# Low parts of q and k behind the masks, their turn in mid-step

### What is the reference?

```python
def _attn_ref(q, k, v, tau):                     # q, k, v: (4, 8, 576, 64)
    scores = scale * np.matmul(q, k.transpose(0, 1, 3, 2))
    thresh = np.max(scores, axis=-1, keepdims=True) - tau
    scores = np.where(scores >= thresh, scores, -1000000000.0)
    scores = scores - np.max(scores, axis=-1, keepdims=True)
    attn = np.exp(scores)
    attn = attn / (np.sum(attn, axis=-1, keepdims=True) + 1e-09)
    return np.matmul(attn, v).astype(np.float32)
...
    x = _moe_ref(x=x, **moe_kwargs)              # 2304 tokens, 512 wide, 8 experts of 1024, top 1
    return _moe2_ref(x=x, **moe2_kwargs)         # 512 -> 2048 -> 512
```

### What was edited?

On VectorE the low split of a group is taken behind the masks of a unit instead of ahead of them, and one unit sooner. On TensorE the turn of a group moves from the end of a step to its middle, ahead of the turn of the probabilities. On ScalarE the high split goes ahead of the copies of the turned probabilities. No operation is added or removed.

```diff
@@ TensorE, pair(), step j @@
                     if not (static(n) and j < 3):
                         turn_out(*((n, j - 3) if j >= 3 else (n - 1, j + UNITS - 3)))
+                    job = group_of(n, j)
+                    if job and (n, j) != (0, 0):
+                        m, g = job
+                        pe.wait_ge(split_lo, GROUPS_PREP * m + g)
+                        if (n, j) == (0, 2):
+                            pe.wait_ge(setup_dve, 11)
+                        prep(m, m % 2, m // 2, g)
                     turn_probs(n, j, 0)
...
                     values_before(n, par, half, j)
                     if more and not is_tail(n, j):
                         turn_probs(n, j, 1)
-                    job = group_of(n, j)
-                    if job and (n, j) != (0, 0):
-                        m, g = job
-                        pe.wait_ge(split_lo, GROUPS_PREP * m + g)
-                        if (n, j) == (0, 2):
-                            pe.wait_ge(setup_dve, 11)
-                        prep(m, m % 2, m // 2, g)
@@ ScalarE, pair(), unit j @@
+                    job = group_of(*before(n, j)) if started else None
+                    if job and (n, j) != (0, 1):
+                        split(job[0], job[0] % 2, job[1])
                     if started:
                         copy_a(*before(n, j), (par + j - 1) % 2 if j else (1 - par) % 2)
                         copy_rest(*before(n, j), (par + j - 1) % 2 if j else (1 - par) % 2)
                     if not (static(n) and j < 2):
                         out_copy(*((n, j - 2) if j >= 2 else (n - 1, j + UNITS - 2)))
-                    job = group_of(*before(n, j)) if started else None
-                    if job and (n, j) != (0, 1):
-                        split(job[0], job[0] % 2, job[1])
@@ VectorE, pair(), unit j @@
-                    job = None if static(n) and j < MAIN else group_of(*before(*before(n, j)))
+                    job = None if static(n) and j < 2 else group_of(*before(n, j))
                     maxima(n, j, 0)
                     if not is_tail(n, j):
                         maxima(n, j, 1)
...
                     if not (static(n) and j < 4) and not late:
                         normalise(*((n, j - 4) if j >= 4 else (n - 1, j + UNITS - 4)))
-                    if job:
-                        split(job[0], job[0] % 2, job[1])
...
                     for h in heads_of(n, j):
                         mask(n, j, h)
                     if late:
                         normalise(n - 1, UNITS - 4)
...
                     if not (static(n) and j == 0):
                         inverse(*before(n, j))
+                    if job:
+                        split(job[0], job[0] % 2, job[1])
```

### Where does the old version spend its time?

The page is one execution under the profiler, slowest core; times in us unless marked ns, Lnnn a source line. Parts: engine busy times, 40 slices in busy tenths (PEclk is TensorE's granted clock), DMA queues, the critical chain, the costliest instruction groups (busy, mean ns, idle before and its releaser), DMA issues.

```text
span 1014.3 us, 19467 instructions
## 1 busy us (share of the span) xinstructions
PE 1002.7 (99%) x6541; PEld 882.8 (87%) x6542; DVE 528.1 (52%) x1206; ACT 390.8 (39%) x814; POOL 337.4 (33%) x446
## 2 busy tenths in 40 slices
PE   8999999999999999999999999999999999999997
PEld 7988998998988788888888889999899999998996
DVE  6888888888987422222212237544444444444442
ACT  5777777777767232222223223321121211111111
POOL 3333334222131789999954542010010100100101
PEclk9999999999999999999999999999999999999999
DMA  5866776776662555665563335000000000000000
GB/s 133 225 153 167 185 190 172 185 187 174 148 178 52 217 196 203 210 210 192 188 201 128 129 130 155 6 32 32 1 32 32 32 12 19 31 0 0 32 1 31
DMA packets 103744, 116.69 MB, mean 115 GB/s; under 512 B 70380, under 2 KB 70412, under 8 KB 103156
## 3 DMA queue, kind: packets, MB, share of 16 engines
q1 hardware_dynamic: 88404, 87.52, 31.5%
q10 hardware_dynamic: 11120, 13.97, 4.3%
q0 software_dynamic: 4144, 14.20, 3.9%
HBM read 68.53 MB, written 19.12 MB: 86 GB/s over the span
## 4 chain that ended last, share of the span: by engine, by line
PE 95%; POOL 2%; DVE 2%; issue 1%; DMA 0%; ACT 0%; POOLq 0%; SPq 0%; DVEq 0%; ACTq 0%
PE bank L790 82%; PE bank L793 13%; POOL ring L690 1%; DVE neg_max L1563 0%; POOL ring L688 0%; DMA qraw<-in_q 0%; DVE probs L1571 0%; POOLq L89 0%; DVE q_st L1588 0%; POOL x_sorted L731 0%; POOL out L783 0%; DVE k_both L1592 0%; ACT probs L1302 0%; DVE k_st L1592 0%; ACT o_row L1527 0%
## 5 line engine op out<-in xcount | busy, mean ns | idle before, releaser
L790 PE MATMUL bank<-x_hi,ring 128*128 128x384 f32 x768 | 210.5, 337 | 0.0
L790 PE MATMUL bank<-ring,g_hi 128*128 128x512 f32 x576 | 179.1, 392 | 0.0
L1504 ACT ACTIVATE g_hi<-act 128x384 fp32r<-128x384 f32 x96 | 50.4, 525 | 298.9 <-DVE act L1947 296.5
L690 POOL TENSOR_TENSOR ring<-stage,ring 128x2048 fp32r<-128x2048 f32 x32 | 147.2, 4600 | 4.8 <-POOL ring L688 0.2
L790 PEld LDWEIGHTS bank<-x_hi,ring 128*128 128x128 f32 x768 | 140.2, 188 | 3.5
L1944 DVE TENSOR_SCALAR neg<-bank,alpha_col 128x384 f32<-128x384 f32 x96 | 59.2, 617 | 150.8 <-PE bank L790 150.8
L790 PE MATMUL bank<-x_lo,ring 128*128 128x384 f32 x384 | 128.9, 336 | 0.0
L1563 DVE TENSOR_REDUCE neg_max<-bank 128x1 f32<-128x576 f32 x144 | 104.5, 753 | 40.9 <-PE bank L790 39.8
L1302 ACT ACTIVATE probs<-bank,neg_max 128x576 f32<-128x576 f32 x144 | 103.3, 741 | 51.5 <-DVE neg_max L1563 51.4
L790 PEld LDWEIGHTS bank<-ring,g_hi 128*128 128x128 f32 x576 | 106.8, 188 | 18.7 <-DVE g_lo L1895 0.3
L790 PE MATMUL bank<-k_st,q_st 128*128 128x288 f32 (+5 forms) x696 | 114.7, 306 | 0.8 <-DVE probs L1571 0.6
(11 more groups left out here) (204 smaller groups left out, 1406.2 us busy)
## 6 DMA issues: line engine op xcount, KB each, us to landing
stage<-in_moe_w SPq DMA_DIRECT2D x26, 1024.0 KB, 5.3
k_st<-k_both SPq DMA_DIRECT2D x60, 288.0 KB, 4.8
x_row<-x_sorted ACTq DMA_DIRECT2D x23, 296.0 KB, 3.2
stage<-in_moe_w SPq DMA_DIRECT2D x12, 512.0 KB, 5.8
y_sorted<-y_row ACTq DMA_DIRECT2D x21, 256.5 KB, 2.9
q_st<-q_hi SPq DMA_DIRECT2D x30, 160.0 KB, 2.8
q_st<-q_lo SPq DMA_DIRECT2D x30, 160.0 KB, 2.9
qraw<-in_q SPq DMA_DIRECT2D x16, 256.0 KB, 3.1
```

The source lines that it names most:

```text
L690: nc.gpsimd.tensor_tensor(lo, src, hi.bitcast(F32), ALU.subtract).then_inc(piece_lo, 2)
L790: return nc.tensor.matmul(dst, lhsT, rhs, start=start, stop=stop)
L1504: nc.scalar.activation(g_hi[f % 3][:, :], act2[f % 2][:, :], ACT.Copy).then_inc(g_hi_ready, 1)
```

### How fast was the old version?

| what | before |
|---|---|
| median of 3 runs | 1015.24 us |
| profiled execution, its own time | 1015.94 us |
| span of its profile | 1014.3 us |
| TensorE busy (matmul) | 1002.7 us, 99% |
| VectorE busy | 528.1 us, 52% |
| ScalarE busy | 390.8 us, 39% |
| GpSimd busy | 337.4 us, 33% |
| mean granted TensorE clock | 0.999 |
| chain that ended last, TensorE's share | 95% |

### Did it help?

The edit hardly moved the run time (-0.32%).

| | before | after |
|---|---|---|
| median | 1015.26 us (1014.88 to 1016.35, 6 runs) | 1011.86 us (1011.52 to 1013.92, 6 runs) |
| ratio, 95% interval | | 0.9968 (0.9955 to 0.9981) |
| profiled execution: its time, span | 1015.94, 1014.3 us | 1013.92, 1012.2 us |
| VectorE idle ahead of the maxima, waiting for TensorE, 20 to 335 us | 39.8 us, 47 times | 23.7 us, 45 times |
| VectorE idle ahead of the masks, waiting for ScalarE, 20 to 335 us | 0.9 us, 2 times | 13.4 us, 31 times |

The kernel became faster by 3.40 us, 0.33%. The matmul records fill TensorE both times (299.62 us before and 299.82 after, of the 300 from 20 to 320 us). What changed on VectorE is the place of its idle time: the low splits went into the idle time ahead of the maxima, and the masks, with no split ahead of them, now wait for the exponentials.

The account below looks back on a forecast made before the run. The prediction took TensorE to bound the attention stage; 0.25 us in each of 13 or 14 pairs gave 3.5 us, less up to 0.5 us in the opening, hence 1012.0 us, between 1008.0 and 1014.8.

Parts of the forecast that it names:

- TensorE bounds, and gains only where it waits on masks: Attention stage: TensorE works without a break except for short mask waits; the scores' weight loads wait 7.4 us in 41 waits.
- The splits of q and k cost nothing behind the masks: VectorE: both low splits fall into idle time ahead of the next maxima, such as 1.14 us, so they cost nothing.
- The high splits, ahead of the copies on ScalarE, cost nothing: ScalarE: the high splits go ahead of copies that have over a microsecond of slack.
- The split of k gives 0.3 us to the masks and not its 0.68: First unit of a pair: masks then wait for the exponentials, so the second mask ends about 0.3 us sooner, not 0.7.
- The tails push the maxima by 0.1 us and the masks still end 0.25 us sooner: Second unit of a pair: small splits delay the maxima about 0.1 us; masks, without 0.4 us before them, end 0.25 sooner.
- The rival: Second unit: small splits push the maxima 0.4 us, TensorE loses 0.15 us in 14 pairs, 1017.3 us; slower had chance 0.08.
- The sum: Attention pairs: TensorE wins 0.25 us in each of 13 or 14 pairs, 3.5 us, less up to 0.5 us in the opening.
- the opening term: Opening: the early turn on TensorE waits for the parameters to be placed, costing up to 0.5 us.
- The ceiling of 7.4 us: Whole gain: it can't exceed some 7.4 us, the total the scores' weight loads wait on the masks.

### Why was the prediction right, and where two of its terms were not?

**The main cause.** The low split of k no longer stands between the maxima and the masks of the first unit of a pair on VectorE. That makes a pair 0.21 us shorter (19.48 us against 19.69, in the kernel with the tails' splits left ahead of the masks), and with the tails moved as well 0.25 us (19.44). With the split of k ahead of the masks again, and the tails with it, but q and k still turned in mid-step and their high parts early, a pair took 19.69 us as before. 14 pairs carry such splits, which makes 3.5 us of 0.25 each; the medians differ by 3.40 us (1015.26 and 1011.86). What the split of k held up is VectorE: from the maxima of the first unit at 169.95 us to the end of the second unit's masks at 177.18, the kernel before shows VectorE busy for all 7.23 us, though it is busy for only 52% of the whole span. In this stretch it is VectorE that sets the time, and its masks decide when the scores of the next unit can load. After the change the same stretch took 6.97 us (170.61 to 177.58), 6.76 of them busy.

What depends on what, with times counted from the first matmul of the first unit's scores at one change of pairs in each trace:

| kernel | maxima of the second unit begin | scores behind its second mask load | plain pair |
|---|---|---|---|
| before | 4.51 us | 8.09 us | 19.69 us |
| k back ahead of the masks, with the tails | 4.52 | 8.09 | 19.69 |
| tails behind the masks, k ahead | 4.90 | 8.14 | 19.74 |
| k behind the masks, tails ahead | 4.33 | 7.88 | 19.48 |
| the whole change | 4.61 | 7.85 | 19.44 |

The differences in the third column are, to 0.01 us, those of the pair. What the late load of the scores gains at this change of pairs, the pair gains.

**TensorE bounds, and gains only where it waits on masks: right about the place.** At a change of pairs its weight loads waited on the masks for 0.16, 0.18 and 0.17 us. After the change the second of these waits is gone (the eight score loads at 173.28 us run behind one wait of 0.17), and the third is still 0.17 us long but comes 0.24 us sooner. Between these waits VectorE sets the time, as told above, and the length of a wait does not show how much is to be gained. The Trainium skill, Perfetto Trace Analysis, section Tensor Engine Instruction (MATMUL, LD_WEIGHTS), says that the end of a matmul in the trace is estimated and not observed, and that weight loads can be pulled ahead of running matmuls. This case agrees: before the change matmuls were busy for 299.62 of the 300 us from 20 to 320 us, which leaves room for 0.4 us, and yet 4.1 us came out of the attention in the traces; in the same 300 us the weight loads were busy for 270.03, so most of them ran beside matmuls.

**The splits of q and k cost nothing behind the masks: right.** VectorE had idled there, 1.14 us before the maxima ahead of which the split of k now runs; 0.55 us of idle time was left behind that split. The split of q gave nothing either: with q behind the masks and k ahead of them a pair took 19.69 us as before. The high splits, ahead of the copies on ScalarE, cost nothing in that same kernel, as the prediction had it.

**The split of k gives 0.3 us to the masks and not its 0.68: right.** Without it the masks wait for the exponential. The second mask of the first unit ended 4.31 us after the scores before and 4.02 after, 0.29 us sooner, and in 20 to 335 us the masks waited 13.4 us for ScalarE where they had waited 0.9.

**The tails push the maxima by 0.1 us and the masks still end 0.25 us sooner: right.** Maxima at 4.61 us against 4.51, and the load behind the masks at 7.85 against 8.09. The tails' splits come out at almost zero because they only change places with the maxima inside the stretch that VectorE fills: alone they push the maxima by 0.39 us and give 0.34 of it back to the masks. Worth 0.04 us with k behind the masks, they cost 0.05 us with k ahead of them.

**The rival, maxima pushed by 0.4 us and a kernel slower by 0.15 us per pair: wrong.** The push is real where the split of k stays ahead of the masks (0.39 us), but the loss was 0.05 us per pair and not 0.15, since the masks no longer have the tails ahead of them. That rival had priced the push and only part of what is given back.

**The sum, 0.25 us in 13 or 14 pairs, less up to 0.5 us in the opening: the total is right, the opening term had the wrong cause.** Of the 13 distances that hold a split of q and one of k, ten gained 0.18 to 0.29 us. The two with the first matmuls of the routing gained 0.38 and 0.39 (19.93 to 19.55 and 19.54), and one late pair took 20.98 us before and 20.28 after. Of this 0.70 some 0.4 to 0.5 may belong to the one profiled execution, since two kernels with k ahead of the masks had 20.48 and 20.56 us there. Together the trace shows 4.1 us, of which 0.20 stands in the 14th distance, where no split of k moved; the medians show 3.4, and the profiled execution of the kernel before took 0.7 us more than its median.

The prediction charged up to 0.5 us to the turn in the opening, which would wait for the parameters. No weight load shows such a wait. There is a loss of 0.15 us, once, and it is VectorE's: with the same early turn and only the tails put back, an inverse stood at 26.98 us as before, and the next at 30.80 instead of 30.65:

```profile
30.80 0.16 DVE L1579 RECIPROCAL row_inv<-row_eps 128x2 f32<-128x2 f32 x1
```

and in the kernel before:

```profile
30.65 0.16 DVE L1579 RECIPROCAL row_inv<-row_eps 128x2 f32<-128x2 f32 x1
```

There the split of q stands, together with VectorE's setup work for the routing, ahead of the tail unit's maxima, which began at 28.43 us instead of 28.27. The first split of k behind the masks more than makes up for it: the first tail unit came at 35.41 us, against 35.49 before.

That the median came within 0.2 us of the predicted 1012.0 us is in part luck: the median of the kernel before alone was 1015.26, 1015.78 and 1016.26 us in three sessions.

**The ceiling of 7.4 us was no real ceiling.** It was the sum of the score loads' waits on masks. After the change these fell to 5.8 us, but the loads of the turns waited 4.5 us on masks instead of 2.6, and their waits under "issue" fell from 8.2 to 4.1. The label of a wait near 0.17 us moves between releasers, so a bound would need the sum over all of them, and that sum is rough too: it fell from 30.5 to 26.5 us with the change, but also to 28.7 in the kernel with k ahead of the masks, whose plain pairs took 19.69 us as before.

**What the other two parts of the diff are for.** With VectorE's part alone the kernel took 1029.74 us, 1.3% more than before, as VectorE stood for 28.5 us before low splits whose high parts were not there. For q and k the turn in mid-step and the early high part give nothing by themselves; together they are what allows the low split to be where it costs nothing. Which of the two is needed for that, no run shows. The Trainium skill, Perfetto Trace Analysis, section Tensor Engine Instruction (MATMUL, LD_WEIGHTS), calls the queues of ScalarE and VectorE strictly first in, first out. The trace of that kernel agrees: maxima whose scores TensorE had begun at 172.32 us started only at 174.38, behind the low split, which had waited 1.09 us for ScalarE.

### What carries over to other kernels?

Ask of side work on an in-order engine not only how long it is but which link of the recurring chain it stands in, and what the next link waits for once it is gone: 0.68 us taken from ahead of the masks gave 0.21 us per pair, since the exponentials came next. Look for the stretch that bounds, not only for the engine: VectorE was 52% busy in all, and busy without a break in the 7.23 us that counted. Moving work between two places inside such a stretch (the tails, ahead of the maxima instead of ahead of the masks) changed a pair by 0.05 us at most; moving it into time in which the engine waits for the bounding engine gives what the chain allows. And such a move is free only if its inputs are there in time, so the producers on other engines have to move with it, or the gain turns into a loss four times as large.

### What was not expected of the hardware?

The opening differed by over 2 us between profiled executions. In the kernel after, and in the one with the tails alone, the first tail unit came at 37.65 and 37.88 us, and the granted clock from 15 to 20 us was 0.70 and 0.74; in the four other profiled kernels, the one before among them, the clock was 1.00 there, and that unit came at 35.41 to 35.73 us (37.17 in the one where every pair was longer). Busy times, granted clock and DMA share by stretch, the kernel after:

```profile
15.00:20.00 5.00, 5.00 (x32) 4.84 (x31) 4.79 (x13) 2.31 (x6) 0.77 (x4) 0.70 0.41 90
```

and the kernel before:

```profile
15.00:20.00 5.00, 4.94 (x40) 4.39 (x39) 4.53 (x12) 3.19 (x8) 0.76 (x4) 1.00 0.39 86
```

In the same 5 us TensorE took 32 matmuls instead of 40; from 17 to 20 us the granted clock of the kernel after was 0.50 to 0.51, the lower of the two levels of 1.2 and 2.4 GHz. But the clock in the rows explains only a part. The kernel after was late already at 15 us: its scores began at 10.63 and 14.57 us, against 8.86 and 13.48 before. Its matmuls took longer from 6.5 us on, though the granted clock is 1.00 in every stretch there. The same ten matmuls, first in the kernel after, then in the one before:

```profile
8.70 2.00 PE L790 MATMUL bank<-ident 128*128 128x128 f32 x10
```

```profile
7.65 1.28 PE L790 MATMUL bank<-ident 128*128 128x128 f32 x10
```

The late opening hid half of the gain in the profiled pair of executions: the spans differ by 2.1 us, the stretch from the first tail unit to the last by 4.1. The other executions of the kernel after had spans from 1009.8 us on, 2.4 us below the profiled one. That the kernel with the tails alone, whose opening is that of the kernel before, shows the same speaks against the change as its cause. What slows the matmuls from 6.5 us on, and what makes the clock fall in some executions and not in others, stays open.
